# Expert layer of a fused attention and mixture-of-experts kernel: weights as the stationary operand, 288 tokens per tile

## The diff under test

Weights become the stationary operand (blocks of 128x128) and the tokens move, 288 at a time, held as three groups of 96 rows, since a gather or scatter takes one row per partition. A tile is now 96 matmuls up and 96 down, each 288 columns wide. The hidden values come out already turned; the result of the second product is copied to `yT` and turned back on TensorE. `W` holds one expert instead of two: the next expert's raw weights wait in a buffer of their own (`raw`) and are split when the tile before has finished with them, the second matrix piece by piece beside the hidden values. The first two tiles' one-hot rows are six groups of 96 instead of two of 128. All buffers from the split weights on lie 416 bytes lower, at multiples of 64. The diff, cut to its core:

```diff
@@ -56,11 +56,17 @@
     NEC = FE // P
     TOKENS = B * S
     JT = T * P
+    GR = 96
+    GPT = S // 2 // GR
+    ET = GR * GPT
     EARLY_T = 2
-    TILES = EARLY_T + (TOKENS - JT // E - E) // P + E
-    TP = TILES + TILES % 2
-    BIG_TILE = 2.0 ** 23 / P
-    FULL = TOKENS // P
+    EARLY_G = EARLY_T * GPT
+    TILES = EARLY_T + (TOKENS - JT // E - E) // ET + E
+    G = TILES * GPT
+    GP = G + G % 2
+    NCMP = TOKENS // ET + 1
+    WHOLE = 1.5 * 2.0 ** 23
+    FULL = TOKENS // ET
...
+        overlay()
+        sb("rows_low", [P, 4, DM])
+        early_oh = sb("early_oh", [P, EARLY_G, T, GR], BF16)
...
+        sb("pad_raw", [P, KC * FF * 2])
+        raw = sb("raw", [P, 2 * EP, ECH])
+        xT_hi = sb("xT_hi", [P, KC, ET], F32R)
+        xT_lo = sb("xT_lo", [P, KC, ET], F32R)
...
+        hT_hi = sb("hT_hi", [P, NEC, ET], F32R)
+        hT_lo = sb("hT_lo", [P, NEC, ET], F32R)
...
+        xg = [rows[0:GR, 12 + g, :] for g in range(GPT)]
+        stage_flat = stage[:, :, :].rearrange("p a b -> p (a b)")
+        y = [stage_flat[0:GR, g * DM:(g + 1) * DM] for g in range(GPT)]
...
+            with eng.Fori(EARLY_T, FULL) as i:
+                step(i)
+            with eng.Fori(FULL, TILES) as i:
+                with eng.If(end >= i):
+                    step(i)
...
+            sp.wait_ge(ch_used, NFC * NBLK)
+            for n in range(2 * EP):
+                load_piece(second, n, raw[:, n, :], raw_loaded[n])
...
+            with sp.Fori(EARLY_T, TILES) as i:
+                with sp.If(table(sp, PREP, i, 1) != 0):
+                    before = table(sp, BEFORE, i, E - 2)
                     following = table(sp, NEXT, i, E - 1)
                     for n in range(2 * EP):
-                        sp.wait_ge(ew_lo, split + n + 1)
-                        if n == EP:
-                            sp.wait_ge(gathered, i * 16 + 32)
-                        load_piece(following, n, n)
-            sp.wait_ge(y_stored, load_last(sp) * 16 + 16)
+                        if n < EP:
+                            sp.wait_ge(up_lo, before * EP + n + 1)
+                        else:
+                            sp.wait_ge(down_lo, before * NEC + (n - EP + 1) * (NEC // EP))
+                        load_piece(following, n, raw[:, n, :], raw_loaded[n])
...
+                pool.wait_ge(x_turned, GPT * i)
                 settled(pool)
-                pool.tensor_copy(gid_now[:, :], gather_id[:, ds(i, 1)]).then_inc(id_copied, 1)
-                pool.wait_ge(id_copied, i - EARLY_T - 1)
+                pool.tensor_copy(gid_now[0:GR, :], gather_id[0:GR, ds(i * GPT, GPT)]).then_inc(id_copied, 1)
+                pool.wait_ge(id_copied, i - EARLY_T + 1)
                 settled(pool)
-                fetch(gid_now[:, :], x2_dram)
+                for g in range(GPT):
+                    fetch(gid_now[0:GR, g:g + 1], x2_dram, g)
...
+                for g in range(GPT):
+                    pool.wait_ge(y_out, i * GPT + g + 1)
+                    settled(pool)
+
+                    pool.indirect_dma_start(out_rows, bass.IndirectOffsetOnAxis(ap=oid_now[0:GR, g:g + 1], axis=0), y[g],
+                                            None, bounds_check=TOKENS - 1, oob_is_err=False).then_inc(y_stored, 16)
...
+            def x_hi(i):
+                for g in range(GPT):
+                    act.wait_ge(x_turned, GPT * i + g + 1)
+                    act.activation(x_part(xT_hi, g), x_turn(i, g), ACT.Copy).then_inc(xT_hi_out, 1)
+
+            def h_hi(i, f):
+                act.wait_ge(a_done, NEC * i + f + 1)
+                act.activation(hT_hi[:, f], bank[:, HB[f % 2], 0:ET], ACT.Relu).then_inc(hT_hi_out, 1)
+
+            def y_copy(i, d):
+                act.wait_ge(b_done, KC * i + d + 1)
+                act.activation(yT[:, d], bank[:, CH[d % 2], 0:ET], ACT.Copy).then_inc(yT_out, 1)
+
+            def up_weights_hi(before):
+                for n in range(EP):
+                    act.wait_ge(raw_loaded[n], 16 * before + 16)
+                    act.activation(expert_piece(0, 0, n), raw[:, n, :].rearrange("p (c f) -> p c f", f=FE), ACT.Copy)\
+                       .then_inc(up_hi, 1)
+
+            def down_weights_hi(f, before):
+                per = NEC // EP
+                if f % per == 0:
+                    act.wait_ge(raw_loaded[EP + f // per], 16 * before + 16)
+                act.activation(down_chunk(0, f), raw[:, EP + f // per, f % per * DM:f % per * DM + DM], ACT.Copy)\
+                   .then_inc(down_hi, 1)
+
+            def next_up_weights(i):
+                with act.If(table(act, FIRST, i, 1) != 0):
+                    up_weights_hi(table(act, BEFORE, i, E - 2))
+
+            def step(i):
+                y_copy(i - 1, KC - 1)
+                first_ = table(act, FIRST, i, 1)
+                with act.If(first_ != 0):
+                    before = table(act, BEFORE, i, E - 2)
+                    for f in range(NEC):
+                        down_weights_hi(f, before)
+                        h_hi(i, f)
+                with act.If(first_ == 0):
+                    for f in range(NEC):
+                        h_hi(i, f)
+                x_hi(i + 1)
+                next_up_weights(i + 1)
+                for d in range(KC - 1):
+                    y_copy(i, d)
...
+                elif stage_ in ("rows0", "rows1", "rows2"):
+                    n = int(stage_[-1])
+                    if n == 0:
+                        dve.wait_ge(x2_stored, 16 * (NBLK - 2))
+                    for i in (2 * n, 2 * n + 1):
+                        dve.tensor_tensor(early_oh[:, i, :, :], lane[:, :].unsqueeze(1).to_broadcast([P, T, GR]),
+                                          early_row[:, i, :].unsqueeze(2).to_broadcast([P, T, GR]), ALU.is_equal)\
+                           .then_inc(early_oh_ready, 1)
...
+            def x_lo(i):
+                for g in range(GPT):
+                    dve.wait_ge(xT_hi_out, GPT * i + g + 1)
+                    dve.tensor_tensor(x_part(xT_lo, g), x_turn(i, g), x_part(xT_hi, g).bitcast(F32), ALU.subtract)\
+                       .then_inc(xT_out, 1)
+
+            def h_lo(i, f):
+                dve.wait_ge(hT_hi_out, NEC * i + f + 1)
+                dve.scalar_tensor_tensor(out=hT_lo[:, f], in0=bank[:, HB[f % 2], 0:ET], scalar=0.0,
+                                         in1=hT_hi[:, f].bitcast(F32), op0=ALU.max, op1=ALU.subtract).then_inc(hT_out, 1)
+
+            def weigh(i):
                 if not (isinstance(i, int) and i == 0):
-                    dve.wait_ge(y_stored, 16 * i)
-                dve.tensor_tensor(y, bank[:, products, 0:DM], slot_p[:, ds(i, 1)].to_broadcast([P, DM]), ALU.mult)\
-                   .then_inc(y_out, 1)
+                    dve.wait_ge(y_stored, 16 * GPT * i)
+                for g in range(GPT):
+                    dve.wait_ge(y_turned, GPT * i + g + 1)
+                    dve.tensor_tensor(y[g], bank[0:GR, Y_TURNED[g], 0:DM],
+                                      slot_p[0:GR, ds(GPT * i + g, 1)].to_broadcast([GR, DM]), ALU.mult)\
+                       .then_inc(y_out, 1)
+
+            def up_weights_lo(before):
+                for n in range(EP):
+                    dve.wait_ge(up_hi, EP * before + n + 1)
+                    dve.tensor_tensor(expert_piece(0, 1, n), raw[:, n, :].rearrange("p (c f) -> p c f", f=FE),
+                                      expert_piece(0, 0, n).bitcast(F32), ALU.subtract).then_inc(up_lo, 1)
+
+            def down_weights_lo(f, before):
+                per = NEC // EP
+                dve.wait_ge(down_hi, NEC * before + f + 1)
+                dve.tensor_tensor(down_chunk(1, f), raw[:, EP + f // per, f % per * DM:f % per * DM + DM],
+                                  down_chunk(0, f).bitcast(F32), ALU.subtract).then_inc(down_lo, 1)
+
+            def next_up_weights(i):
+                with dve.If(table(dve, FIRST, i, 1) != 0):
+                    up_weights_lo(table(dve, BEFORE, i, E - 2))
+
+            def step(i):
+                first_ = table(dve, FIRST, i, 1)
+                with dve.If(first_ != 0):
+                    before = table(dve, BEFORE, i, E - 2)
+                    for f in range(NEC):
+                        down_weights_lo(f, before)
+                        h_lo(i, f)
+                with dve.If(first_ == 0):
+                    for f in range(NEC):
+                        h_lo(i, f)
+                x_lo(i + 1)
+                next_up_weights(i + 1)
+                weigh(i - 1)
...
+            def up_chunk(i, f):
+                if f == 0:
+                    pe.wait_ge(xT_out, GPT * i + GPT)
+                    if not (isinstance(i, int) and i < 2):
+                        pe.wait_ge(y_out, GPT * i - GPT)
+                elif f > 1:
...
+                    pe.wait_ge(hT_out, NEC * i + f - 1)
+                cols = slice(f * P, f * P + P)
+                w_hi, w_lo = expert_part(0), expert_part(1)
...
```

(129 more changed lines are left out.)

632 lines of the change are left out of this document (187 added, 445 removed).

## The program it belongs to

```python
# attention (4 batches, 8 heads, 576 positions, 64 wide), then a token mix and an FFN 512 -> 2048 -> 512, then:
B, S, D, E, F = 4, 576, 512, 8, 1024
logits = x @ w_gate
local_gate = sigmoid(x @ w_local)
for b in range(B):
    prev_e = -1
    for s in range(S):
        fresh_e = argmax(logits[b, s])
        e = fresh_e if s == 0 or local_gate[b, s] < 0.5 or prev_e < 0 else prev_e
        prev_e = e
        p = softmax(logits[b, s])          # denominator + 1e-9
        out[b, s] = p[e] * (maximum(x[b, s] @ w1[e], 0) @ w2[e])
```

## The kernel as it stood

| | before |
| --- | --- |
| time, three runs | 852.67, 853.88, 852.57 us, median 852.67 |
| the profiled execution, its span | 852.8 us |
| TensorE busy | 835.5 us, 98% of the span |
| VectorE, ScalarE, GpSimd busy | 401.6, 339.5, 244.9 us |
| granted TensorE clock, 600 to 820 us | 1.00 of full speed |
| a tile in the middle of the expert stage, from the first hT_lo split (line 1450) of one to that of the next | 707.63 to 719.69 us: 12.06 us |
| tiles (weighings by line 1462) in the whole stage | 20 |
| loads of expert weights (1 MB each, four for an expert) | 16 |
| last weighing by VectorE (line 1462) | 846.40 to 847.09 us |
| mean weight load of 128x128 recorded (PEld) | 188 ns |

### One profiled run, no edit

How to read it: one execution, slowest core, us unless ns; L and a number is a source line. 1 busy time by engine, 2 the same in 40 slices (tenths; PEclk the granted TensorE clock), 3 DMA queues, 4 the chain that set the end, 5 groups by cost and what they waited for, 6 DMA issues and landing times.

```text
span 852.8 us, 19745 instructions
## 1 busy us (share of the span) xinstructions
PE 835.5 (98%) x7380; PEld 723.5 (85%) x7381; DVE 401.6 (47%) x731; ACT 339.5 (40%) x752; POOL 244.9 (29%) x288
## 2 busy tenths in 40 slices
PE   8899999999999999999999999999999999999996
PEld 7898999799999899789989988988778888888885
DVE  4677777521255345326535763552774522612221
ACT  4677677411046226314613622551342523422221
POOL 4977887794000000000000000019252222112211
PEclk9999999999999999999999999999999999999999
DMA  6554343238322011102201210513522611311111
GB/s 159 141 139 126 108 121 92 65 124 26 3 86 63 25 50 62 38 1 75 63 13 50 63 36 38 198 50 115 182 94 105 241 49 44 122 49 49 44 34 49
DMA packets 36174, 68.03 MB, mean 80 GB/s; under 512 B 11352, under 2 KB 11480, under 8 KB 36120
## 3 DMA queue, kind: packets, MB, share of 16 engines
q1 hardware_dynamic: 26168, 44.90, 19.5%
q10 hardware_dynamic: 6512, 11.64, 4.6%
q0 software_dynamic: 3440, 10.75, 3.9%
HBM read 57.84 MB, written 9.98 MB: 80 GB/s over the span
## 4 chain that ended last, share of the span: by engine, by line
PE 92%; DVE 2%; POOL 2%; ACT 2%; issue 1%; ACTq 0%; POOLq 0%; DVEq 0%
PE bank L1749 24%; PE bank L1751 23%; PE bank L1750 23%; PE bank L1689 4%; PE bank L1634 4%; PE bank L1659 4%; PE bank L1644 1%; PE bank L1960 1%; PE bank L1796 1%; PE bank L1622 1%; PE bank L1825 1%; PE bank L1675 1%; DVE stage L1212 1%; ACT stage L1013 1%; PE bank L1952 1%
## 5 line engine op out<-in xcount | busy, mean ns | idle before, releaser
L1181 DVE SCALAR_TENSOR_TENSOR hid_lo<-bank,hid_hi 128x384 fp32r<-128x384 f32 x96 | 53.5, 557 | 210.2 <-ACT hid_hi L989 210.1
L1751 PE MATMUL bank<-uT_hi,W 128*128 128x384 f32 x384 | 129.6, 337 | 0.0
L1749 PE MATMUL bank<-uT_hi,W 128*128 128x384 f32 x384 | 129.4, 337 | 0.0
L1750 PE MATMUL bank<-uT_lo,W 128*128 128x384 f32 x384 | 128.9, 336 | 0.0
L989 ACT ACTIVATE hid_hi<-bank 128x384 fp32r<-128x384 f32 x96 | 46.9, 489 | 186.9 <-PE bank L1751 186.7
L1013 ACT ACTIVATE stage<-stage 128x512 f32<-128x512 f32 x135 | 84.6, 627 | 77.4 <-DVE stage L1212 70.9
L1749 PE MATMUL bank<-W,hid_hi 128*128 128x512 f32 x288 | 114.0, 396 | 0.3 <-DVE hid_lo L1181 0.3
L1751 PE MATMUL bank<-W,hid_lo 128*128 128x512 f32 x288 | 113.7, 395 | 0.0
L1750 PE MATMUL bank<-W,hid_hi 128*128 128x512 f32 x288 | 113.4, 394 | 0.0
L1212 DVE TENSOR_TENSOR stage<-rows,stage 128x512 f32<-128x512 f32 x135 | 88.9, 686 | 11.2 <-ACT stage L1013 8.5
L1450 DVE TENSOR_TENSOR hT_lo<-bank,hT_hi 128x512 fp32r<-128x512 f32 x34 | 23.3, 686 | 129.8 <-ACT hT_hi L1078 129.4
(11 more groups left out here) (305 smaller groups left out, 1533.2 us busy)
## 6 DMA issues: line engine op xcount, KB each, us to landing
rows<-in_moe_w SPq DMA_DIRECT2D x12, 1024.0 KB, 6.2
stage<-gate_rows ACTq DMA_DIRECT2D x38, 256.0 KB, 3.2
stage<-in_moe_w_ch SPq DMA_DIRECT2D x16, 512.0 KB, 4.2
qk_raw<-in_q SPq DMA_DIRECT2D x32, 144.0 KB, 3.7
vv<-in_v SPq DMA_DIRECT2D x32, 144.0 KB, 2.8
x_rows<-rows SPq DMA_DIRECT2D x6, 768.0 KB, 3.2
qk_raw<-in_k SPq DMA_DIRECT2D x30, 144.0 KB, 3.8
late_stage<-in_moe_w SPq DMA_DIRECT2D x4, 1024.0 KB, 6.8
```

Source lines behind the costliest of these rows:

```text
L1181: dve.scalar_tensor_tensor(out=hid_lo[:, n % 2], in0=bank[:, HB[n % 2], 0:TOK], scalar=0.0, in1=hid_hi[:, n % 2].bitcast(F32), op0=ALU.max ...
L1749: pe.matmul(dst, lhs_hi, rhs_hi, start=start, stop=False)
L1750: pe.matmul(dst, lhs_hi, rhs_lo, start=False, stop=False)
L1751: return pe.matmul(dst, lhs_lo, rhs_hi, start=False, stop=stop)
```

## Timing with the edit

Run time stayed within half a per cent, down by 0.32%.

| | before | after |
| --- | --- | --- |
| median | 853.85 us (9 runs, 852.53 to 858.88) | 851.12 us (9 runs, 849.50 to 852.06) |
| ratio to before | | 0.9968, 95% interval 0.9955 to 0.9980 |
| the profiled execution, its span | 852.8 us | 849.0 us |
| the FFN's last sum begins on VectorE | 593.28 us | 596.07 us |
| last matmul of the last tile begins | 845.77 us | 831.51 us |

The change makes the kernel 0.3% faster, 2.7 us at the medians, where 10 were forecast. The three stretches of the profiled executions add up to its 3.8 us: the FFN ends 2.8 us later, the expert stage up to its last matmul is 17.1 us shorter (252.5 to 235.4), and what follows the last matmul is 10.5 us longer.

A forecast was written before the change was run, and what follows sets the result against it. TensorE was taken to bound the expert stage. From 852.7 us: matmuls 9 less, transposes 3 less, end 2.5 more, first waits 1 more, addresses and branches 1 to 2 back, giving 843 us, range 834 to 852.

The forecast's parts named there:

- Number of tiles: Expert stage: 576 tokens per expert, two tiles of 288, so twenty tiles become eight full ones and the padding goes.
- Matmuls: Expert stage: 960 at 0.227 us (218 us) become 1536 at 0.136 us (209 us), 9 us less.
- transposes: Expert stage on TensorE: 23 us in all become 20 us, at no more than 0.107 us each, 3 us less.
- waits in the first tiles: Expert stage: first tiles wait on VectorE, which does the routing between their splits; 1 us more allowed.
- Weight loads: Expert-stage rival: 188 ns loads can't hide behind 0.12 us of columns, about 923 us; chance of slower overall 0.10.
- The end: After the last tile: a copy, a last turn, three weighings and three scatters where one of each was, 2.5 us more.
- the branches: Fewer branches, counted together with the shift of addresses: 1 to 2 us back.
- Addresses: The shift of buffer addresses, counted together with fewer branches: 1 to 2 us back.

The follow-up runs named there:

- three bursts: The changed kernel with its 54 one-hot id products in the FFN made in three bursts of 18 instead of one: 851.28 us, ratio 0.9974.

## Looking back

### Why the prediction was wrong

The forecast was 843 us, 10 below the kernel before, with 834 to 852 as the range; the times were 851.12 us against 853.85, 0.3% less. The way was right and the size was not. The main cause is what comes behind the last tile: from the last matmul to the end the profiled kernel before takes 7.0 us and the changed one 17.5, and 5.5 of these 10.5 us go when the loop over tiles that don't exist is guarded by one test. With that alone the kernel took 843.75 us, ratio 0.9894 (0.9879 to 0.9909). That this is near the forecast of 843 is chance: the matmuls gave 5 us more than forecast, and the end without that loop and the FFN took about as much back.

- **Number of tiles: right.** The forecast read 576 tokens per expert out of 0.39 MB of gather and scatter and took eight full tiles of 288. The trace has eight.
- **Matmuls: right in kind, too small.** Forecast were 0.136 us for 288 columns and 9 us gained; measured are 0.133 us, so 960 matmuls of 0.227 us (218 us) became 1536 of 0.133 us (204 us), 14 us less. The other 3 us of the stage's 17 are all that is not one of these matmuls, 34 us before and 31 after: transposes above all, for which 3 us less were forecast (1.16 us a tile for twenty tiles before, about 2.5 for eight after; the eighth tile's last turn stands behind the last matmul, in the end), and waits in the first tiles, for which 1 us more was forecast. One wait did come there: 2.0 us for a copy that ScalarE made behind a weight split. With the copy ahead of the split the stage was 2.3 us shorter in the profile.
- **Weight loads: right.** The strongest way to a slower kernel was a load of 188 ns that can't hide, 923 us. Matmuls of 96 and of 192 columns both go at 0.112 us, so a load costs no more than that: it hides behind 288 columns, with 0.02 us to spare. 188 ns is a record's length, not a pace.
- **The end: the step that failed.** "A copy, a last turn, three weighings and three scatters", 2.5 us more, was the forecast; it is 10.5 us. Without the walk it is still 5.0: from the last matmul's start to the first weighing 2.35 us where it was 0.63 (a copy and a turn), two more scatters behind each other 2.5 us, and the last write lands 0.9 us later. The other 5.5 us are the walk: TensorE stood still for 5.06 us, and the last turns behind it ran at the lower clock. The changed kernel can need 17 tiles and has 8, so nine tests fail on each engine, and this walk now stands ahead of the last turns with nothing queued behind it to run meanwhile. The diff showed the loop, and the kernel before had the same kind of loop; there three failed tests lay ahead of the last tiles' products, and taking them out gave 852.29 us, ratio 0.9993 (0.9984 to 1.0003). The forecast took the branches for a gain. Doubling the empty passes on TensorE alone cost 6.5 us (850.14 to 856.64), the test on TensorE alone gave most of it back (845.90 us), and on ScalarE alone nothing (850.26 us): TensorE's walk is the longer one, ScalarE's hides behind it.
- **The FFN: left out of the sum.** The forecast saw the groups of 96 rows only in the expert stage. They also make the 18 one-hot products in the FFN into 54, and each is slower: the burst grew from 0.61 to 2.56 us. In four of nine profiled executions the granted clock then falls, to 0.57 over the next four us. From the split of hidden values that begins 0.7 us after the burst's start to the next one it takes 4.8 us before, 6.7 after where the clock stays and 8.2 where it falls, so 1.9 or 3.5 us are lost. The FFN's end, 2.8 us later in the two profiles compared, is the rougher measure: two executions of the kernel before, one of them with a shorter last loop behind the FFN, end it 2.5 us apart. With 128 columns loaded instead of 96 for 45 of the 54, the burst took 1.70 us and the clock stayed behind it, in both profiled executions. The Trainium skill ("TensorE: Matmul & The Clock Gate", section "Weight-path perf modes — Fast Weight Load (FWL) and DoubleRow") says that the fast load of weights is on only for 128 of them in a type other than FP32; by that rule, 47 ns a product with 96 columns and 31 ns with most of 128 agree.
- **Addresses: nothing.** The forecast gave them and fewer branches 1 to 2 us back. 32 bytes off the multiples of 64 the kernel took 849.86 us, with the same ratio to before (0.9966) as on them (0.9968).

The sum in the profiled executions: -17.1 (stage) + 10.5 (end) + 2.8 (FFN) = -3.8 us.

The best version has the one test, the copy ahead of the split and one-hot loads of 128 columns: 840.12 us, ratio 0.9851 (0.9838 to 0.9864), 1.5% below the kernel before. What stays open is why the clock falls behind the same burst in some executions only, whether the shorter bursts prevent it, and what decides on a standstill in the attention stage, 3.0 us with three bursts, 1.4 in the kernel before and none in the changed one.

### What to carry to other kernels

A loop sized for the worst case is paid on each engine for every pass that is not taken, and how much of it shows depends on what stands behind it: put the walk where the engine has work queued, or one test around it, and look at it again whenever the last work of an engine moves. When tiles grow, list what happens once per kernel (last copy, last turn, last stores) with its own chain, since it grows with the tile while the loop gains. When the size of a group changes, follow it to every place that uses it, in other stages too.

### What the runs showed of the hardware that was not expected

- A pass of a counted loop whose test fails, with the loop's own branch, costs TensorE's queue 0.73 us (6.6 us for nine more passes), with no code fetched in each. ScalarE stood for 5.26 us over nine, so an estimate of 0.58 us a pass; its walk was not lengthened.
- With 128x128 FP32 weights the pace was 0.112 us whether 96 or 192 columns moved; from 288 columns on (0.133), over 384 (0.176) to 512 (0.227 in the expert stage), the columns set it, at 0.42 ns each and 13 to 16 ns more.
- Bf16 products of five columns go at 47 ns with 96 stationary columns, and at 28 ns with 128.
- Behind 2.56 us of such narrow products the granted clock fell to 0.57 over 4 us in the kernel after, and it fell in four of nine profiled executions; behind 1.52 to 1.70 us of them, or three bursts of 0.94 us, it did not in any of five. That is too few to show more than the fact.
